# Spreading the intake of two row blocks over eleven steps of a three-stage attention and expert kernel

## What was changed

Four things are changed. The rows of blocks 1 and 2 are taken in over steps 1 to 11 (and row 17 in step 15), each at a place behind that step's own work: on ScalarE behind `h_hi_d`, on VectorE between the outputs of `down`, whose first now goes ahead of the last two low parts of `hD`, on GpSimd behind the low parts of the weights. The GpSimd sums of a unit's weights no longer wait for `up`; ScalarE's `w1_high` waits for it. In step 0 the three plain products come first, before those of the sums, and the high and low parts of a pair are made in smaller pieces with semaphores of their own. At the end of the first experts ScalarE signals for tiles that don't exist, so that GpSimd waits for two fixed values in place of a chain of branches.

```diff
 
-            def w1_of(n, par, turn, used):
-
+            def w1_sums(n, par, turn):
                 pool.wait_ge(w1_in[par], 16 * turn)
-                pool.wait_ge(up_ps, used)
                 weight_sums(n, par).then_inc(wsum_ok, 1)
+
+            def w1_lows(n, par):
                 pool.wait_ge(w1_hi, n - 1)
                 w1_low(par)
...
-            tail = [load_code(pool, j) for j in range(SURE_TILES, TILES_B)]
-            pool.wait_ge(y_out[0], 16 * SURE_TILES // 2)
-            pool.wait_ge(y_out[1], 16 * SURE_TILES // 2)
-            for j in range(SURE_TILES, TILES_B):
-                with pool.If(tail[j - SURE_TILES] // 16 % 2 > 0):
-                    pool.wait_ge(y_out[j % 2], 16 * (j // 2 + 1))
+            for i in range(2):
+                pool.wait_ge(y_out[i], 16 * TILES_B // 2)
             for n in range(BT):
                 fetch(n)
 
-            pool.wait_ge(x2T_ps, BT)
-            for n in range(BT, BT + 3):
-                fetch(n)
-            w1_of(2, 0, 2, 6)
-            pool.wait_ge(x2_ok, BT + 2)
-            fetch(BT + 3)
-            w1_of(3, 1, 2, 12)
-            pool.wait_ge(x2_ok, BT + 4)
-            fetch(BT + 4)
-            w2_of(2, 0)
-            pool.wait_ge(x2_ok, BT + 5)
-            pool.wait_ge(x2T_ps, BT + 1)
...
-            pool.wait_ge(x2T_ps, 2 * BT + 1)
-            fetch(2 * BT + 5)
-            w1_of(UNITS + 1, 1, 9, 6 * UNITS)
-            w2_of(UNITS, 0)
+
+            for n in range(2, SOLO + 2):
+                if n == 2:
+                    pool.wait_ge(x2T_ps, BT)
+                    for r in range(BT, BT + 3):
+                        fetch(r)
+                w1_sums(n, n % 2, n // 2 + 1)
+                if n == SOLO + 1:
+                    pool.wait_ge(x2_ok, 2 * BT + 5)
+                    pool.wait_ge(x2T_ps, 2 * BT + 1)
+                    fetch(2 * BT + 5)
+                w1_lows(n, n % 2)
+                if n == 3:
+                    pool.wait_ge(x2_ok, BT + 2)
+                    fetch(BT + 3)
+                if n == 5:
+                    pool.wait_ge(x2_ok, BT + 4)
+                    fetch(BT + 4)
+                if n == 7:
+                    pool.wait_ge(x2_ok, BT + 5)
+                    pool.wait_ge(x2T_ps, BT + 1)
+                    fetch(BT + 5)
+                if n == 11:
+                    pool.wait_ge(x2_ok, 2 * BT + 2)
+                    fetch(2 * BT + 3)
+                if n == 12:
+                    pool.wait_ge(x2_ok, 2 * BT + 4)
+                    fetch(2 * BT + 4)
+                if n > 2:
+                    w2_of(n - 1, (n - 1) % 2)
+                if n == 9:
+                    pool.wait_ge(x2T_ps, 2 * BT)
...
@@ -855,16 +849,30 @@
             pe.wait_ge(y_ok, TILES_B)
             for n in range(BT):
                 x2_turn(n)
-            pe.wait_ge(x2_sum_hi, 3)
+
+            pe.wait_ge(x2_hi, 6)
+            pe.wait_ge(x2_plain, 3)
+            pe.wait_ge(w1_ok, 1)
+            product(0, 0, A11, B11, bank[0]).then_inc(up_ps, 1)
+            product(0, 0, A22, T4, bank[4])
+            pe.wait_ge(m1_ok, 1)
+            product(0, 0, A12, B21, bank[0], first=False)
+            pe.wait_ge(x2_sum_hi, 6)
             pairs_read(3)
-            pe.wait_ge(w1_ok, 1)
-            up(0, 0, 0)
-
-            for n in range(1, 4):
+            product(0, 0, S2, T2, bank[1]).then_inc(up_ps, 1)
+            product(0, 0, S3, T3, bank[2]).then_inc(up_ps, 1)
+            product(0, 0, S1, T1, bank[3]).then_inc(up_ps, 2)
+            pe.wait_ge(cx, 3)
+            product(0, 0, S4, B22, bank[3], first=False).then_inc(up_ps, 1)
+
+            turns = {2: 3, 4: 4, 7: 5}
+            for n in range(1, 8):
                 pe.wait_ge(w1_ok, n + 1)
-                pairs_read(n + 1 if n > 1 else 3)
...
-                    with act.If(codes[u] // 16 % 2 > 0):
-                        y_store(g, u)
+                    return
+                with act.If(codes[u] // 16 % 2 > 0):
+                    y_store(g, u)
+                with act.Else():
+
+                    act.wait_ge(y_out[u % 2], 16 * (j // 2))
+                    act.sem_inc(y_out[u % 2], 16)
 
...
 
-            def pair_copy(i):
-
+            def pair_hi(i):
+
+                blk = (i // 3) % 2
                 act.wait_ge(x2T_ps, 2 * i + 1)
                 if i:
                     act.wait_ge(x2_lo, i)
                 act.copy(sx[:, 3, :, :], quarters(2 * i)[:, 0, :, :])
-
-            def pair_hi(i):
-
+                act.copy(x2o[:, blk, A22, 0, :, cols(i)], quarters(2 * i)[:, 1, :, :]).then_inc(x2_hi, 1)
+                act.wait_ge(x2T_ps, 2 * i + 2)
+                act.copy(x2o[:, blk, 0:2, 0, :, cols(i)], quarters(2 * i + 1)).then_inc(x2_hi, 1)
+
+            def sums_hi(i):
                 blk = (i // 3) % 2
-                act.wait_ge(x2T_ps, 2 * i + 2)
-                act.copy(x2o[:, blk, A22, 0, :, cols(i)], quarters(2 * i)[:, 1, :, :])
-                act.copy(x2o[:, blk, 0:2, 0, :, cols(i)], quarters(2 * i + 1)).then_inc(x2_hi, 1)
...
@@ -1130,9 +1142,11 @@
                 act.wait_ge(cx, 5 * s + 5)
                 act.activation(hD[:, buf, 0, 1, 0:HALF], cs[:, 0, :], ACT.Relu).then_inc(hD_hi, 1)
 
-            def w1_high(n, par):
+            def w1_high(n, par, used):
...
-            h_hi_d(0, 0)
-            for n in range(BT, BT + 3):
-                scale_first(n)
-            w1_high(2, 0)
-            scale_first(BT + 3)
-            h_hi_d(1, 1)
-            pair_copy(3)
-            pair_hi(3)
-            sums_hi(3)
-            w1_high(3, 1)
-            scale_first(BT + 4)
-            w2_high(0, 2, BT)
-            scale_first(BT + 5)
...
+            scaled = {1: (6, 7), 3: (8, 9), 5: (10,), 6: (11,), 9: (12, 13), 10: (14, 15), 11: (16,), 15: (17,)}
+            turned = {2: 3, 4: 4, 7: 5, 15: 6, 16: 8}
+            for s in range(SOLO):
+                h_hi_d(s, s % 2)
+                if s in turned:
+                    pair_hi(turned[s])
+                    sums_hi(turned[s])
+                for n in scaled.get(s, ()):
+                    scale_first(n)
+                w1_high(s + 2, s % 2, 6 * s + 6)
+                if s:
+                    w2_high((s + 1) % 2, (s + 1) // 2 + 1, BT * s)
...
-            def pair_lo(i):
+            def pair_plain(i):
                 blk = (i // 3) % 2
                 dve.tensor_tensor(x2o[:, blk, 0:2, 1, :, cols(i)], quarters(2 * i + 1),
-                                  x2o[:, blk, 0:2, 0, :, cols(i)].bitcast(F32), ALU.subtract)
+                                  x2o[:, blk, 0:2, 0, :, cols(i)].bitcast(F32), ALU.subtract).then_inc(x2_plain, 1)
+
+            def pair_lo(i):
+                blk = (i // 3) % 2
+                dve.wait_ge(x2_sum_hi, 2 * i + 1)
+                dve.tensor_tensor(x2o[:, blk, S1:S3, 1, :, cols(i)], sx[:, 0:2, :, :],
+                                  x2o[:, blk, S1:S3, 0, :, cols(i)].bitcast(F32), ALU.subtract)
+                dve.wait_ge(x2_sum_hi, 2 * i + 2)
+                dve.tensor_tensor(x2o[:, blk, S3:OPS, 1, :, cols(i)], sx[:, 2:4, :, :],
+                                  x2o[:, blk, S3:OPS, 0, :, cols(i)].bitcast(F32), ALU.subtract).then_inc(x2_lo, 1)
...
                 dve.tensor_tensor(three, three, bank[4][:, 0:HALF], ALU.subtract).then_inc(cx, 1)
                 dve.wait_ge(up_ps, 6 * s + 6)
                 dve.tensor_tensor(both, both, bank[3][:, 0:HALF], ALU.add).then_inc(cx, 1)
+                if outputs:
+                    outputs(0)
                 dve.wait_ge(hD_hi, 4 * s + 3)
                 low(buf, 0, HALF, three)
                 dve.wait_ge(hD_hi, 4 * s + 4)
                 low(buf, 1, 0, both)
-
-            def accumulate(s, b, e, behind, first=0, end=BT):
-
-                for t in range(first, end):
+                if outputs:
+                    for t in range(1, BT):
+                        outputs(t)
+
+            def accumulate(s, b, e, behind, extras={}):
+
+                def output(t):
                     to, p = acc[:, (b + 1) % 2, t, :], probn[:, BT * b + t, bass.ds(e, 1)]
                     dve.wait_ge(yD_ps, BT * s + t + 1)
                     if behind:
...
+                        extras[t]()
+
+                return output
 
             combine(0)
...
+            def pair_in(i):
+
+                return {0: lambda: pair_sums(i), 1: lambda: pair_plain(i), 2: lambda: pair_lo(i)}
+
+            def rows_in(*ns):
+                return {t + 1: lambda n=n: combine(n) for t, n in enumerate(ns)}
 
             hidden(0, 0)
+            extras = {1: rows_in(6, 7), 2: pair_in(3), 3: rows_in(8, 9), 4: pair_in(4), 5: rows_in(10), 6: rows_in(11),
+                      7: pair_in(5), 9: rows_in(12, 13), 10: rows_in(14, 15), 11: rows_in(16)}
+            for n in range(1, SOLO - 1):
+
+                hidden(n, n % 2, accumulate(n - 1, 0, (n - 1) // QUARTERS, int(n > 1), extras.get(n, {})))
+            last = pair_in(6)
```

(4 more changed lines are left out.)

165 lines of the change are left out of this document (40 added, 125 removed).

## The program it belongs to

```python
x = attention(q, k, v)            # 2304 rows of 512
for e in range(8):                # first experts: the best two of eight for each row
    h = relu(x[mask] @ w1[e]); out[mask] += weight * (h @ w2[e])
for e in range(4):                # second experts: all four for all rows
    h = np.maximum(x @ w1[e], 0.0)          # 512 -> 1024
    out += p[:, e:e + 1] * (h @ w2[e])      # 1024 -> 512
```

## The kernel as it stood

| what | value |
|---|---|
| median of 3 runs | 1496.77 us (1495.77 to 1503.64) |
| the profiled execution | 1504.66 us, span 1502.6 us |
| busy share | PE 91%, DVE 48%, POOL 43%, ACT 26% |
| mean granted clock of TensorE | 0.96 of full |
| attention and first experts | up to about 660 us |
| second experts | from there to the end |

### Profiler output for the unedited kernel

One profiled execution on the slowest core, in us unless ns is written; L12 is line 12 of the kernel. 1 busy time (PEld: TensorE's weight loads), 2 busy tenths in 40 slices (PEclk: granted clock), 3 DMA queues, 4 the chain that ended last, 5 costly groups with the idle time before them and its releaser, 6 DMA issues.

```text
span 1502.6 us, 22621 instructions
## 1 busy us (share of the span) xinstructions
PE 1373.0 (91%) x6969; PEld 1206.9 (80%) x6970; DVE 717.5 (48%) x1287; ACT 398.0 (26%) x734; POOL 647.4 (43%) x421
## 2 busy tenths in 40 slices
PE   6884799999999999954589999889999999999999
PEld 5884688888888888844469999779898989989897
DVE  5657422222222222215466666676666565665655
ACT  2443122222222222213233333332222222222311
POOL 1226357275382662724446667633332234222320
PEclk9887799999999999976789999999999999999999
DMA  9737233242332422222212213220010000100002
GB/s 272 254 108 277 73 127 115 82 154 84 112 130 74 151 98 98 85 86 77 72 55 70 70 56 113 92 90 28 29 56 28 28 28 28 55 28 28 14 0 84
DMA packets 64105, 131.86 MB, mean 88 GB/s; under 512 B 4984, under 2 KB 22520, under 8 KB 63992
## 3 DMA queue, kind: packets, MB, share of 16 engines
q1 hardware_dynamic: 45432, 86.79, 17.1%
q0 software_dynamic: 6528, 22.42, 4.8%
q10 hardware_dynamic: 12096, 22.03, 4.3%
HBM read 106.57 MB, written 28.84 MB: 90 GB/s over the span
## 4 chain that ended last, share of the span: by engine, by line
PE 45%; DVE 3%; issue 2%; POOL 1%; ACT 1%; DMA 1%; DVEq 0%; POOLq 0%; ACTq 0%
PE banks L851 24%; PE banks L824 21%; DMA acc<-y_sorted,y_pos_int 1%; POOL unit_w_ops L487 1%; DVE hD L1580 1%; DVE acc L1618 0%; POOL acc L526 0%; DVE x_ops L1576 0%; DVE acc L1551 0%; DVE x_sums L1562 0%; ACT block_sums L1123 0%; ACT hD L1129 0%; DVE x_sums L1565 0%; DVE x_sums L1563 0%; ACT acc L1095 0%
## 5 line engine op out<-in xcount | busy, mean ns | idle before, releaser
L851 PE MATMUL banks<-unit_w,hD 128*128 128x512 f32 x1728 | 405.8, 392 | 7.9 <-DVE acc L1618 6.2
L824 PE MATMUL banks<-x_ops,unit_w_ops 128*128 128x384 f32 x2016 | 368.4, 340 | 37.8 <-ACT block_sums L1123 29.0
L824 PEld LDWEIGHTS banks<-x_ops,unit_w_ops 128*128 128x128 f32 x2016 | 359.5, 192 | 43.9 <-ACT block_sums L1123 30.3
L851 PEld LDWEIGHTS banks<-unit_w,hD 128*128 128x128 f32 x1728 | 322.5, 188 | 78.5 <-DVE acc L1618 10.1
L1618 DVE SCALAR_TENSOR_TENSOR acc<-banks,prob_norm,acc 128x512 f32<-128x512 f32 x270 | 199.0, 747 | 95.0 <-PE banks L851 91.7
L748 PE MATMUL banks<-expert_w,xT 128*128 (+1 forms) x960 | 234.1, 400 | 1.6 <-DVE xT L1405 1.6
L774 PE MATMUL banks<-expert_w,hT 128*128 (+1 forms) x960 | 226.0, 391 | 2.8 <-issue 2.8
L774 PEld LDWEIGHTS banks<-expert_w,hT 128*128 128x128 f32 x960 | 181.3, 189 | 40.7 <-issue 3.0
L748 PEld LDWEIGHTS banks<-expert_w,xT 128*128 128x128 f32 x960 | 180.7, 192 | 39.5 <-issue 1.9
L1518 DVE COPY y_rows<-banks 128x512 f32<-128x512 f32 x40 | 27.6, 691 | 338.9 <-PE banks L774 338.9
L544 POOL TENSOR_TENSOR expert_w<-raw_weights,zeros 128x2048 f32 x28 | 100.8, 3600 | 191.6 <-PE banks L774 173.6
(11 more groups left out here) (177 smaller groups left out, 1202.7 us busy)
## 6 DMA issues: line engine op xcount, KB each, us to landing
raw_weights<-in_w SPq DMA_DIRECT2D x32, 1024.0 KB
raw_weights<-in_w1b SPq DMA_DIRECT2D x32, 512.0 KB, 3.4
raw_weights<-in_w2b SPq DMA_DIRECT2D x32, 512.0 KB, 3.2
x_rows<-x_sorted ACTq DMA_DIRECT2D x44, 256.0 KB, 2.6
y_sorted<-y_rows ACTq DMA_DIRECT2D x40, 256.0 KB, 2.0
out<-acc SPq DMA_DIRECT2D x18, 256.0 KB, 2.0
qT<-in_q SPq DMA_DIRECT2D x3, 1152.0 KB, 16.5
kv_half<-in_k SPq DMA_DIRECT2D x5, 576.0 KB, 11.6
```

The source lines that it names most:

```text
L824: mm = pe.matmul(dst[:, 0:HALF], w1o[:, par, st, b, c, :], x2o[:, blk, a, mv, c, :], start=(first and t == 0), stop=(t == 5), skip_group_c ...
L851: mm = pe.matmul(bank[5 + t % 3][:, :], hD[:, buf, st, c, P * t:P * t + P], w2o[:, par, mv, D * c:D * c + D], start=(n == 0), stop=(n == 3 ...
```

## Forecast, written ahead of the run

TensorE, 91% busy, was taken as the bound, with 51.4 us lost in seven steps; less 3.0 + 4.7 + 1.0 left over, plus 1.5 from the first step: -44 us. Forecast 1454 us, range 1444 to 1464.

## Measured

The edit saved 2.7% of the run time.

The changed kernel takes **1456.86 us** (median of 4 runs, 1448.34 to 1458.72), the kernel before 1496.27 us beside it (4 runs). The ratio is 0.9726, 95% interval 0.9678 to 0.9775: 39.4 us less. The forecast was 1454 us within 1444 to 1464.

The account below looks back on a forecast made before the run.

Parts of the forecast that it names:

- Rows fetched and used within one step: Steps 1 to 11 and 15: spreading rows removes 28.8 us of TensorE waits and 6.9 us of low clock, -35.7 us.
- the rival that they move: Waits move, not go: rows late for another reason in two or three places, 8 us each; 1470 to 1480 us, 4%.
- U(1) to U(17): From the first matmul of `up` in step 1 to that in step 17: about 262 us instead of 304.85.
- Pair steps 2, 4 and 7: Steps taking in pairs 3, 4, 5: two short stops each in `down`, 3.0 us left over; bounds 1.5 and 5.7.
- Steps 15 and 16: Steps taking in pairs 6, 7, 8: 4.7 us left over, third-sum wait about halved; bounds 2.5 and 8 us.
- Combines beside GpSimd: Row combines on VectorE colliding with GpSimd in seven steps: 1.0 us left over for all; bounds 0 and 7.
- First step: Step 0: plain products 1.4 us earlier, smaller pieces and first sum 1.3, less a stop of 1.1; -1.5 us, bounds 0 and -3.
- the new tail: End of first experts, ScalarE signals replacing GpSimd's branches: 0, bounds -2.0 and +1.5 us.
- Weight sums ahead: GpSimd makes the next unit's sums without waiting for `up`: worth 0, hidden because weights are ready a step ahead.
- Behind U(17): From the first matmul of `up` in step 17 to the end: nothing changes, 0, bounds ±1 us.
- The 7.9 us that I couldn't place: Profiled execution's excess over the earlier median of 1496.77 us; if all lay in removed waits, the median gains only 36.
- the sixth that I took off: A sixth of the unplaced 7.9 us, taken off in forecasting 1454 us for the median.

Follow-up runs that it names:

- e2: Changed kernel with only rows 8 and 9 scaled ahead of step 2's copy of the first product again; that step went from 17.73 to 22.78 us.
- e3: Changed kernel with rows 12 to 16 taken in late again, in steps 13 to 15; U(1) to U(17) took 270.38 us, against 263.40.
- e8: Changed kernel with `up` behind pair steps 2 and 4 waiting only for the pair's plain low parts; U(1) to U(17) took 259.68 us, against 263.40.
- e10: Changed kernel with old step 0 order, old first-experts tail, `up` behind all three pair steps waiting for plain parts, early output only to step 16; 1445.26 us, ratio 0.9657.
- e11: e10 plus pair 7's low parts of sums behind step 16's adds, `down(15)` waiting for plain parts alone; 1447.11 us, ratio to the kernel before 0.9644.
- e12: e11 without the early first output in any step; 1448.24 us, ratio to the kernel before 0.9666.
- e1: Changed kernel keeping only the rows' new places and smaller pair pieces, all other edits as before; 1461.1 us, ratio to the kernel before 0.9743.
- e5: Changed kernel with the first experts' end as before (branches on GpSimd, no ScalarE signals); from the first experts' last matmul to U(1) 42.25 us, against 44.59.
- e7: Changed kernel with GpSimd's weight sums waiting for `up` again; U(1) to U(17) took 264.22 us, against 263.40.
- e6: Changed kernel with output 0 behind all low parts of `hD` again; U(1) to U(17) 263.41 us, from U(17) to the end 492.30, against 493.35.
- e4: Changed kernel with step 0's products in the old order and waits; from the first experts' last matmul to U(1) 43.86 us, against 44.59.

## Afterwards

### Why the prediction was right, and which terms were not

**Rows fetched and used within one step: right.** The waits behind the copy of the first product were to fall under 2 us and are gone, so the rival that they move is refuted. The term was -35.7 us; e2 and e3 bring the mechanism back in single places, with the wait and the slow matmuls behind it.

**U(1) to U(17): 262 us forecast, 263.40 measured.** What is left over beyond undisturbed steps (253.4 us) is 10.0 us against 8.7. In its parts:

- Pair steps 2, 4 and 7: 3.0 us forecast, 53.55 - 3 x 16.34 = 4.5 measured. The two stops inside `down` are 0.4 us together (8.78 us for 8.36), not 1.0. The rest is the stop that I had ruled out by 0.3 us of slack: the low parts of the sums end after `up` wants to start, since they collide with GpSimd. I had costed collisions for combining rows and not for these subtractions, which have two SBUF operands as well. e8 and e10 confirm it, 1.0 to 1.4 us a step.
- Steps 15 and 16: 4.7 us forecast; 37.50 us less two steps and three turns of 0.8 us is 4.0 measured. The sum was good by luck: step 15 loses 1.0 us, where pair 6 and the waiting turns were put at about 2, and in step 16 the wait for the third sum was to halve to 0.7 us and is 2.28. In four of the other executions the same step also had the low clock behind that wait, up to 1.6 us more. e11 shows that pair 7's low parts ahead of the adds are the reason, held 2.23 us by GpSimd.
- Combines beside GpSimd: 1.0 us forecast, 0 measured. VectorE shows the collision (the second combine in step 1 takes 1.47 us at 703.86, the first 0.74 at 702.54), but steps 3, 5, 6 and 9 to 11 take 15.50 to 15.59 us. With the early output it is covered; e12 without it loses 2.3 us in steps 9 and 10.
- Step 1: 1.5 us at the low clock, forecast as none, and chance, as argued above.

The Trainium skill, SBUF — State Buffer, section "SBUF: two separate sides", says that a VectorE instruction with two SBUF inputs and a GpSimd instruction that reads SBUF lock each other out for the whole of one. The trace agrees: `L1552` of step 16 ends at 939.67, behind the end of `L491` at 939.12.

**First step: -1.5 us forecast, 0.0 measured** (44.60 and 44.59 us from the mark). The term that failed is the new tail, taken at 0 with +1.5 as a bound; it is +1.4 us at the first fetch. The early start was won as written, and more: 29.4 us from the first fetch to U(0) before, 26.2 now. Some 2 us of the 3.2 come from the smaller pieces (27.3 us in e1), which were put at 1.3, and 1.1 to 1.35 from the plain products, put at 1.4. The stop of the new order in step 0 was put at 1.1 us and is 0.8 (1.9 us idle for 1.1). What the sum left out is step 0's clock: 0.78 in the changed kernel and 0.85 before. With the old tail (e5) it was 0.87, and U(1) came 2.35 us earlier than before the change.

**Weight sums ahead: 0 forecast, 0.8 us won at most** (e7). **Behind U(17): 0 forecast, +0.6 measured.** The early output costs 1.1 us there, which e6 and e10 to e12 don't pay.

**The 7.9 us that I couldn't place** lie ahead of the mark, as far as one profile of the kernel before can tell: M was at 660.39 in that execution, the latest of fourteen, while the median of 1496.27 us with 842.2 behind the mark puts it at about 652. The changed kernel's two profiles are at 645.26 and 655.19 with 801.3 behind the mark in both. So the 7.9 us weren't in the gain, and the sixth that I took off had no ground. The sum itself, 42.7 + 1.5 = 44.2 us, was 3.3 too much beside the 40.9 measured from the mark: 1.5 for the first step, 1.2 for U(1) to U(17), 0.6 for the end. M moves mostly with TensorE's granted clock ahead of it: over the fourteen executions the same matmuls take 585.9 to 602.2 us, and the idle time between them is 54.4 to 61.6. Why that clock differs stays open, and so does what sets the clock of steps 0, 1 and 16.

### What to carry to other kernels

A copy that the bottleneck engine waits for should have nothing ahead of it in its queue that waits for a transfer issued in the same step: three rows did that here and cost 36 us of 1500. When work is moved behind a step's own, list every instruction of VectorE with two SBUF operands that now meets GpSimd, not only the new ones, and put those last that nobody waits for soon; a wait should name the last reader of what is overwritten and nothing later. Compare two profiles from a mark behind unchanged code, since the total can differ by 15 us ahead of it, and compare the granted clock of a step before its microseconds are given to an edit. Here e4 alone made plain products first look like a loss.

### What the hardware showed that I had not expected

- Taking the branches from an idle engine cost time. With GpSimd's eight branches the first fetch is 4.96 or 4.97 us behind the mark, in the six executions with the old tail; with the waits and signals in ScalarE's queue in their place it is 6.31 or 6.32, in the eight with the new one. What in that queue takes the time wasn't tried apart.
- The same order of instructions began a step at the full clock in some executions and at the low one in others: 7.5 or 9.0 us for the 42 matmuls of `up(1)`. Behind the same wait of 2.24 to 2.28 us in step 16 the clock stayed full in six executions and was low for a while in two (0.92 in the mean of the step).
- A collision holds VectorE for very different times: one subtraction of 128x512 with both operands in SBUF took 0.69 us free, and 1.22, 1.30 or 2.23 us beside GpSimd, by how much of GpSimd's instruction was left: 1.68 us of `L491` behind the start of the longest, and 0.68 us of `L469` behind the start of the second, that took 1.22.
